# Windowed attention beside two gated products: the maximum as the exponential's bias, and the sums left by the exponential

**Profile.** The page is one execution under the profiler, slowest core; times in us unless marked ns, Lnnn a source line. Parts: engine busy times, 40 slices in busy tenths (PEclk is TensorE's granted clock), DMA queues, the critical chain, the costliest instruction groups (busy, mean ns, idle before and its releaser), DMA issues.

```text
span 1116.7 us, 18361 instructions
## 1 busy us (share of the span) xinstructions
PE 1045.0 (94%) x5760; PEld 840.7 (75%) x5760; DVE 841.2 (75%) x1285; ACT 715.1 (64%) x1357; POOL 508.8 (46%) x558
## 2 busy tenths in 40 slices
PE   5449999989989999999999999999999999999998
PEld 4437777866767778888888888876688888888886
DVE  3637778879578786957759858879768869588784
ACT  3545666558456555956659577776477777577763
POOL 2554888503768750079930655400765302656100
PEclk9759999999999999999999999999999999999999
DMA  9724787695677788767697443375443486433673
GB/s 312 235 67 138 225 258 235 222 289 174 196 235 223 235 277 238 227 199 220 211 293 222 134 156 95 95 245 184 141 152 98 146 264 199 152 99 104 193 212 105
DMA packets 191535, 215.17 MB, mean 193 GB/s; under 512 B 19152, under 2 KB 166608, under 8 KB 191440
## 3 DMA queue, kind: packets, MB, share of 16 engines
q1 hardware_dynamic: 191440, 213.99, 61.9%
HBM read 167.78 MB, written 46.14 MB: 192 GB/s over the span
## 4 chain that ended last, share of the span: by engine, by line
PE 76%; DVE 7%; POOL 6%; DMA 4%; ACT 2%; issue 2%; SPq 2%; ACTq 0%; DVEq 0%
PE ps L735 24%; PE ps L736 23%; PE ps L737 23%; POOL wr L965 4%; PE ps L694 2%; DMA alpha_sb<-in_alpha 2%; DVE hl L1398 2%; PE ps L717 2%; DMA wraw<-w_scr 2%; PE ps L706 1%; DVE xraw L925 1%; DVE wr L1318 1%; SPq L549 1%; PE ps L666 1%; DVE s L1387 1%
## 5 line engine op out<-in xcount | busy, mean ns | idle before, releaser
L965 POOL TENSOR_TENSOR wr<-wraw,wr 128x256 fp32r<-128x256 f32 x384 | 363.5, 974 | 460.1 <-ACT wr L1073 458.7
L1398 DVE TENSOR_TENSOR hl<-s,hl 128x512 fp32r<-128x512 f32 x336 | 233.9, 711 | 67.1 <-ACT hl L1147 66.2
L735 PE MATMUL ps<-xs,wr 128*128 128x512 f32 x672 | 271.1, 403 | 10.0 <-POOL wr L965 5.5
L735 PE MATMUL ps<-hl,wr 128*128 128x512 f32 x672 | 266.9, 397 | 10.8 <-DVE hl L1398 6.7
L736 PE MATMUL ps<-xs,wr 128*128 128x512 f32 x672 | 264.0, 393 | 0.0
L737 PE MATMUL ps<-xs,wr 128*128 128x512 f32 x672 | 263.8, 393 | 0.0
L737 PE MATMUL ps<-hl,wr 128*128 128x512 f32 x672 | 262.5, 391 | 0.0
L736 PE MATMUL ps<-hl,wr 128*128 128x512 f32 x672 | 262.3, 390 | 0.0
L1073 ACT CAST wr<-wraw 128x512 fp32r<-128x512 f32 (+1 forms) x356 | 207.7, 596 | 71.7 <-DMA wraw<-w_scr 50.5
L1147 ACT CAST hl<-s 128x512 fp32r<-128x512 f32 x336 | 201.6, 622 | 44.8 <-PE ps L737 43.4
L735 PEld LDWEIGHTS ps<-hl,wr 128*128 128x128 f32 x672 | 126.3, 188 | 51.0 <-issue 25.1
(11 more groups left out here) (68 smaller groups left out, 1118.2 us busy)
## 6 DMA issues: line engine op xcount, KB each, us to landing
wraw<-w_scr SPq DMA_DIRECT2D x384, 128.0 KB, 2.7
wraw<-in_w SPq DMA_DIRECT2D x288, 128.0 KB, 2.3
wr<-l_scr SPq DMA_DIRECT2D x192, 128.0 KB, 2.8
quarter<-in_w SPq DMA_DIRECT2D x36, 512.0 KB, 4.7
w_scr<-quarter SPq DMA_DIRECT2D x32, 512.0 KB, 4.3
l_scr<-wr SPq DMA_DIRECT2D x96, 128.0 KB, 2.2
wqk<-in_qk SPq DMA_DIRECT2D x32, 320.0 KB, 3.2
wv<-in_v SPq DMA_DIRECT2D x32, 192.0 KB, 3.9
```

Source lines behind the costliest of these rows:

```text
L735: pe.matmul(ps, w_hi, x_hi_, start=first, stop=False, skip_group_check=True)
L965: pool.tensor_tensor(wr[:, n % WR, LO, :], wraw[:, n % WR, LO, :], wr[:, n % WR, HI, :].bitcast(F32), ALU.subtract).then_inc(w_lo, 1)
L1398: dve.tensor_tensor(hl[:, m % HR, LO, :], src[:, :], hl[:, m % HR, HI, :].bitcast(F32), ALU.subtract).then_inc(g_lo, 1)
```

**Timings so far.**

| what | value |
|---|---|
| median of 3 runs | 1118.34 us (1113.84 to 1118.75) |
| profiled execution | 1118.49 us, span 1116.7 us |
| TensorE matmul busy | 1045.0 us, 94% of the span |
| VectorE busy | 841.2 us, 75% |
| ScalarE busy | 715.1 us, 64% |
| GpSimd busy | 508.8 us, 46% |
| chain that ended last | TensorE 76%, VectorE 7%, GpSimd 6%, DMA 4%, ScalarE 2% |

**Task.**

```python
scores = scale * np.matmul(q_c, k_full.transpose(0, 1, 3, 2))
scores = scores - np.max(scores, axis=-1, keepdims=True)
a = np.exp(scores)
a = a / (np.sum(a, axis=-1, keepdims=True) + 1e-09)
out[:, :, c_start:c_end] = np.matmul(a, v_full)
...
h = x @ w_in                                          # first layer
x = (h - np.tanh(h)) @ w_out
h = x @ w_in                                          # second layer
y = (np.maximum(h, 0.0) + alpha * np.minimum(h, 0.0)) @ w_out
```

**Patch.** Instead of one subtraction on VectorE and one exponential over all four pairs, ScalarE runs four exponentials of 96 columns per window, one for each pair of heads; each takes the negated maximum as its bias and leaves the sum of its row in a column of `rows`. The scores are kept negated, so that a minimum gives the negated maximum, and the exponential's scale is -1. VectorE's reduction for the sums, with the extra column of 1e-9 that it read, is replaced by an addition of 1e-9 to the four sums. The exponential waits for the maximum (`w_max`) instead of the subtraction (`w_shifted`).

```diff
@@ -289,8 +289,7 @@
         quarters = [sb(f"quarter_{j}", P + 4 * j * WU * 4, [128, 4, WU]) for j in range(JOBS0 - 1)]
         wqk = sb("wqk", P, [128, 2, PAIRS * QW])
         wv = sb("wv", P + 2 * PAIRS * QW * 4, [KEYS, 2, DM])
-        wprobe = sb("wprob", P + (2 * (PAIRS * QW + DM) + PAIRS * 128) * 4, [128, 3, PAIRS, KEYS + 1])
-        wprob = wprobe[:, :, :, 0:KEYS]
+        wprob = sb("wprob", P + (2 * (PAIRS * QW + DM) + PAIRS * 128) * 4, [128, 3, PAIRS, KEYS])
         wprobT = sb("wprobT", P + 2 * (PAIRS * QW + DM) * 4, [KEYS, PAIRS, 128])
         P += KT * 2 * N * 4
         quarters += [sb(f"quarter_{JOBS0 - 1 + j}", P + 4 * j * WU * 4, [128, 4, WU]) for j in range(2)]
@@ -358,7 +357,6 @@
         ws_done = sem("ws_done")
         w_masked = sem("w_masked")
         w_max = sem("w_max")
-        w_shifted = sem("w_shifted")
         w_exp = sem("w_exp")
         w_sum = sem("w_sum")
         w_rcp = sem("w_rcp")
@@ -1031,9 +1029,13 @@
                 a.then_inc(x_taken, 1)
 
             def window_exp(v):
-                act.wait_ge(w_shifted, v + 1)
-                p = wprob[:, v % 3, :, :]
-                act.activation(p, p, ACT.Exp).then_inc(w_exp, 1)
+
+                act.wait_ge(w_max, v + 1)
+                for n in range(PAIRS):
+                    p = wprob[:, v % 3, n, :]
+                    a = act.activation(p, p, ACT.Exp, bias=nmax[:, v % PR, n:n + 1], scale=-1.0,
+                                       accum_out=rows[:, v % PR, n:n + 1])
+                a.then_inc(w_exp, 1)
 
             def window_take_probT(b, v):
                 act.wait_ge(wt_done, v + 1)
@@ -1277,25 +1279,20 @@
                 dve.wait_ge(ws_done, v + 1)
                 if v >= 3:
                     dve.wait_ge(wt_done, v - 2)
-                if v % BW < 3:
-                    dve.memset(wprobe[:, v % 3, :, KEYS:KEYS + 1], 1e-9)
                 j = (BW + v) % JB
                 kind = 1 if j == 0 else 2 if j == JB - 1 else 0
                 k = window_at(v // BW, v % BW)
                 p = wprob[:, v % 3, :, :]
                 dve.scalar_tensor_tensor(
-                    out=p, in0=ws_ps[k >= LATE][:, 0:PAIRS * KEYS].rearrange("p (n k) -> p n k", n=PAIRS), scalar=SCALE,
+                    out=p, in0=ws_ps[k >= LATE][:, 0:PAIRS * KEYS].rearrange("p (n k) -> p n k", n=PAIRS), scalar=-SCALE,
                     in1=mask[:, kind:kind + 1, :].to_broadcast([128, PAIRS, KEYS]),
-                    op0=ALU.mult, op1=ALU.subtract).then_inc(w_masked, 1)
+                    op0=ALU.mult, op1=ALU.add).then_inc(w_masked, 1)
                 dve.wait_ge(w_masked, v + 1)
-                dve.reduce_max(nmax[:, v % PR, 0:PAIRS], p, AX.X).then_inc(w_max, 1)
-                dve.wait_ge(w_max, v + 1)
-                dve.tensor_tensor(p, p, nmax[:, v % PR, 0:PAIRS].unsqueeze(2).to_broadcast([128, PAIRS, KEYS]),
-                                  ALU.subtract).then_inc(w_shifted, 1)
+                dve.tensor_reduce(nmax[:, v % PR, 0:PAIRS], p, AX.X, ALU.min).then_inc(w_max, 1)
 
             def window_sum(v):
                 dve.wait_ge(w_exp, v + 1)
-                dve.reduce_sum(rows[:, v % PR, 0:PAIRS], wprobe[:, v % 3, :, :], AX.X).then_inc(w_sum, 1)
+                dve.tensor_scalar(rows[:, v % PR, 0:PAIRS], rows[:, v % PR, 0:PAIRS], 1e-9, None, ALU.add).then_inc(w_sum, 1)
                 dve.wait_ge(w_sum, v + 1)
                 dve.reciprocal(prcp[:, v % PR, 0:PAIRS], rows[:, v % PR, 0:PAIRS]).then_inc(w_rcp, 1)
 
```

**Estimate beforehand.** TensorE was taken to bound both window stretches, with about 6 us at most to win; ScalarE's added 30 to 53 us, partly paid back, left about zero with a small cost: 1119 us, 8 in 10 between 1112 and 1132.

**Effect.** Run time stayed within half a per cent, up by 0.36%.

The changed kernel took 1120.64 us (median of 12 runs, 1117.83 to 1123.2), the kernel before beside it 1116.99 us (12 runs, 1113.84 to 1119.05): 1.0036 times as long, 95% interval 1.0022 to 1.0050, so about 4 us more.

What follows compares the result with a forecast made beforehand.

Steps and rivals of the forecast that it cites:

- a small cost where ScalarE falls behind: In the window stretches: gains and losses sum to about zero, leaving a small cost; within 0.5% of before had chance 0.61.
- TensorE as the bound: Window stretches, 95 to 225 and 310 to 425 us: TensorE busy 128.02 of 130 and 111.06 of 115 us; about 6 us winnable.
- a small addition: VectorE, 32 windows: loses subtraction (747 ns) and reduction (548 ns), 41 us in all; gains an addition to four columns, unpriced.
- ScalarE's bill: ScalarE, each window: four exponentials for one and their sums, up to 1.67 us more; 30 to 53 us over 32 windows.
- What is paid back: ScalarE, each window: the exponential starts one subtraction earlier, repaying part; what follows it should be late by 0.2 to 1 us.
- the path by which lateness reaches TensorE: Window stretches: late ScalarE copies make TensorE wait; only one copy of a finished result, 3.1 us, was a wait of note.
- the copies that free result banks: ScalarE's copies in the windows: in the slower case the burst of exponentials holds them up and TensorE stalls.
- Its slower case: All 32 windows: ScalarE's burst delays copies that free result banks, TensorE stalls about 0.5 us in each; 1134 us.

**Why the prediction was right, and where it was not.**

The time. It was forecast at 1119 us, likeliest within 0.5% of before, with a small cost where ScalarE falls behind; it came at 1120.64 us, 0.36% (0.22 to 0.50%) over before. The main cause is the reads of the sums on ScalarE. With the four exponentials and their bias but no reads the kernel took 1115.37 us, 0.26% less than before; with the reads put back, into columns that nobody uses, and VectorE's work left as it was, 1121.9 us, 0.38% more than before. The two stretches with windows took 253.07 us without the reads and 257.10 with them. The 0.26% without the reads does not show in these stretches, and its cause is open.

TensorE as the bound. The prediction held that TensorE bounds the stretches, so that work taken off VectorE buys nothing, and that was right: VectorE's busy time fell by 21.7 us (from 841.2 to 819.5 us) and the stretches grew by 4.3 us. The fall was forecast at 41 us less a small addition, but the addition took 0.49 us per window in the mean. When VectorE's reduction was exchanged for the addition, both without reads, the stretches changed by 0.15 us. The whole times, taken on two chips, were 0.26% under before with the reduction and 0.02% over it with the addition; that difference is open.

ScalarE's bill. The prediction took 365 ns for an exponential with a bias and up to 0.18 us for a sum, 0.94 to 1.67 us more in each window. The engine was held 1.45 us in place of 0.43, so 1.02 us more: inside the bounds, but by another sum, and so in part by luck. Four exponentials with a bias start 266 ns apart (median), though each is recorded with 362 to 365 ns, and a read adds 93 ns to that, though it is recorded with 188 ns. The lengths in the profile overlap; what the engine's stream pays is the distance from start to start. The opening of the kernel before showed this already, eight such exponentials in 2.23 us:

```profile
...
9.88 2.23 ACT L1012 ACTIVATE prob<-prob,nmax 128x96 f32<-128x96 f32 x8 [7.86 <-DVE nmax L1264]
...
```

The section "What ACT_TABLE_LOAD costs" of the page "ScalarE: Activation LUTs" of the Trainium skill states that ACTIVATE instructions back to back overlap by about 93 ns; the trace agrees (363 less 266 is 97 ns).

What is paid back. The prediction let the exponentials start one subtraction earlier, which takes back 0.75 us of the longer time that the group of exponentials holds ScalarE. In the mean this was right: the group starts 1.80 us after its scores in place of 2.34, and ends at 3.35 in place of 2.86, so 0.49 us late, within the 0.2 to 1 us that were forecast. It is not so in each window: in nine of the 32 the group starts no more than 0.04 us earlier and ends 0.98 to 1.04 us later. In eight of these nine ScalarE had not been idle before the exponential, so it had no wait for the subtraction to lose. Without the reads it ends at 2.92, 0.06 us later than before, and the stretches grow by 0.16 us. With the four exponentials and reads in the kernel before, where the subtraction stays in front of them, it ends at 3.63 and the kernel took 1127.62 us, 0.89% more.

The step that failed is the path by which lateness reaches TensorE. The prediction looked at the copies that free result banks and saw one wait of note. The wait that grew is another: the products with the values come one product unit (six matmuls) behind the transposes, 1.6 to 2.6 us after them, and between them ScalarE must copy the transposed probabilities, which stands in its stream behind the exponentials of a later window, a cast and other copies. This wait went from 0.8 us in 3 windows to 3.3 us in 7, and TensorE's gaps in front of these products, over the usual 0.33 us, from 0.94 to 4.16 us in sum: 3.2 of the 4.3 us by which the stretches grew. Its trace was in the profile of before: the small wait itself. The wait for the copy of a finished result, which the prediction had named, went from 3.1 to 2.3 us. Its slower case, a stall of 0.5 us in each of the 32 windows and 1134 us, did not come: gaps over 0.4 us stood in front of these products in 8 windows, and in 3 before. With one more unit between transposes and products the wait for the transposed probabilities vanished, and the stretches took 258.45 us with the change and 258.34 without it; both are longer than with the old distance (257.23 and 252.91 us), because the edit costs time elsewhere.

**What to carry to other kernels.**

Before moving work to an engine with idle time, look for the consumer with the least slack behind that engine's in-order stream: here ScalarE was busy 59% of the stretches before and 71% after, and half a microsecond of lateness in the mean still cost 4 us. A wait of a few tenths of a microsecond in a profile can mark a place without slack, and is then not a place without importance. Price short instructions by the distance between their starts, and a sum that an activation leaves as an instruction of its own.

**What the runs showed of the hardware that was not expected.**

VectorE's addition to four columns was meant to be small. In the change (operations on the tile; durations are least, median and most in ns):

```profile
...
L1295 DVE TENSOR_SCALAR rows<-rows x32: 159/576/765, 98.5 to 420.0; 128x4 f32<-128x4 f32 x32
...
```

In one window it starts at 138.03 and ends at 138.73 us, and the GpSimd operation beside it starts at 137.64 and ends at 138.71 us. In 22 of the 24 windows in which GpSimd worked beside it, it ended 22 to 29 ns after a GpSimd operation. In the eight windows in which GpSimd did nothing beside it, it took 159 to 171 ns. The median of 576 ns is longer than the reduction over 388 columns that it replaced (548 ns). The section "Who interferes with whom" of the page "SBUF — State Buffer" of the Trainium skill says that VectorE and GpSimd share a pair of ports that one of them holds for a whole instruction, and that VectorE's operation with a scalar can need it while a reduction does not; the traces agree, in that the addition waits as told and the 32 reductions of the kernel before all took 543 to 554 ns, 26 of them beside a GpSimd operation:

```profile
...
L1298 DVE TENSOR_REDUCE rows<-wprob x32: 543/548/554, 99.9 to 419.4; 128x4 f32<-128x388 f32 x32
...
```

The longer addition made no more than 0.15 us of difference to the stretches.

A sum that an exponential leaves is read by an instruction of its own. With a bias, exponential and read take 360 ns from start to start (median), 93 ns more than the exponential alone; without a bias the two take 266 ns (1.08 us for four pairs in the kernel before with this load). The exponential without a bias was not run without its read, so what the read adds there is not shown.
